# GpSimd's trip turned: two w1 pieces split between the output scatters of the expert before

### What is the reference?

```python
def _moe_ref(x, w_gate, w1, w2):           # x: 3072 x 512, w1: 8 x 512 x 1024, w2: 8 x 1024 x 512
    ...                                    # greedy assignment: assigned[token] = expert, 384 tokens each
    for e in range(E):
        mask = assigned == e
        h = np.maximum(x[mask] @ w1[e], 0.0)
        out[mask] = h @ w2[e]
    return out

def _moe2_ref(x, w_in, w_out, alpha):      # w_in: 512 x 2048, w_out: 2048 x 512
    h = x @ w_in
    g = np.maximum(h, 0.0) + alpha * np.minimum(h, 0.0)
    return g @ w_out
```

### Which lines change?

GpSimd subtracts w1 piece 2 of the next expert ahead of the first scatter and piece 3 between the first and the second; the last trip is written out by itself and keeps the scatters together. ScalarE takes the high parts of pieces 2 and 3 ahead of the Relu of slices 0 and 1 instead of behind it. SyncE waits for the landing of the scatters behind the later loads of the next trip instead of ahead of them; its first trip is written out too.

```diff
--- before.py
+++ after.py
@@ -846,15 +846,21 @@
                     load_w1(r, e, 3)
 
                 first_loads(0)
-                with sp.Fori(0, NE) as r:
+                def later_loads(r):
                     e = sp.value_load(estar[0:1, 0:1], min_val=0, max_val=NE - 1)
                     for c in range(2, FC):
                         if c + 2 < FC:
                             load_w1(r, e, c + 2)
                         load_w2(r, e, c)
+
+                later_loads(0)
+                first_loads(1)
+                with sp.Fori(1, NE) as r:
+                    later_loads(r)
+                    sp.wait_ge(t_sc, 16 * CT * r)
+                    sp.sem_inc(t_free, 1)
                     first_loads(r + 1)
-                    sp.wait_ge(t_sc, 16 * CT * (r + 1))
-                    sp.sem_inc(t_free, 1)
+                sp.wait_ge(t_sc, 16 * CT * NE)
                 for n in range(2):
                     sp.wait_ge(t_ld1[n], 16 * (FC // 2 * NE + 2))
 
@@ -892,9 +898,16 @@
                 split_w1(0, 1)
                 split_w2(0, 0)
                 split_w2(0, 1)
-                with pool.Fori(0, NE) as r:
-                    split_w1(r, 2)
-                    split_w1(r, 3)
+                split_w1(0, 2)
+                split_w1(0, 3)
+
+                def store_rows(r, c):
+                    pool.wait_ge(t_o[c % 2], r + 2 if c % 2 else 2 * r + 3 + c // 2)
+                    pool.sem_inc(t_hold[0], 1)
+                    pool.indirect_dma_start(out, bass.IndirectOffsetOnAxis(ap=idx_now[:, c:c + 1], axis=0), osb[:, c, :], None,
+                                            bounds_check=N - 1, oob_is_err=False).then_inc(t_sc, 16)
+
+                def trip(r, last):
                     for c in range(2, FC):
                         if c + 2 < FC:
                             split_w1(r, c + 2)
@@ -908,12 +921,19 @@
                         if GATHER <= s < GATHER + 4:
                             (split_w1, split_w1, split_w2, split_w2)[s - GATHER](r + 1, (s - GATHER) % 2)
                     pool.wait_ge(t_now, r + 1)
-                    for c in (0, 2, 1):
-
-                        pool.wait_ge(t_o[c % 2], r + 2 if c % 2 else 2 * r + 3 + c // 2)
-                        pool.sem_inc(t_hold[0], 1)
-                        pool.indirect_dma_start(out, bass.IndirectOffsetOnAxis(ap=idx_now[:, c:c + 1], axis=0), osb[:, c, :], None,
-                                                bounds_check=N - 1, oob_is_err=False).then_inc(t_sc, 16)
+                    if last:
+                        for c in (0, 2, 1):
+                            store_rows(r, c)
+                    else:
+                        split_w1(r + 1, 2)
+                        store_rows(r, 0)
+                        split_w1(r + 1, 3)
+                        store_rows(r, 2)
+                        store_rows(r, 1)
+
+                with pool.Fori(0, NE - 1) as r:
+                    trip(r, False)
+                trip(NE - 1, True)
 
             @block.scalar
             def _(act):
@@ -947,10 +967,12 @@
                                 act.activation(yT[0][:, d, :], psY[d][:, 0:CAP], ACT.Copy).then_inc(t_yh, 1)
                         if what == "h":
                             act.wait_ge(t_h, SLOTS * r + s + 1)
+                        if what == "h" and s < 2:
+                            hi_w1(r, s + 2)
                         if what == "h" and s < FC:
                             act.wait_ge(t_y, used(r, s - 3))
                             act.activation(hT[0][:, s % 3, :], psH[s % 2][:, 0:CAP], ACT.Relu).then_inc(t_hh, 1)
-                            if s + 2 < FC:
+                            if 4 <= s + 2 < FC:
                                 hi_w1(r, s + 2)
                         elif what == "h":
                             g = s - FC
```

### Where does the old version spend its time?

One profiled execution on the slowest core, in us unless ns is written; L12 is line 12 of the kernel. 1 busy time (PEld: TensorE's weight loads), 2 busy tenths in 40 slices (PEclk: granted clock), 3 DMA queues, 4 the chain that ended last, 5 costly groups with the idle time before them and its releaser, 6 DMA issues.

```text
span 1142.8 us, 22381 instructions
## 1 busy us (share of the span) xinstructions
PE 1073.5 (94%) x7479; PEld 944.1 (83%) x7479; DVE 605.4 (53%) x1939; ACT 467.9 (41%) x1137; POOL 431.2 (38%) x422
## 2 busy tenths in 40 slices
PE   5999999339999999999999999999999999999997
PEld 4888787229888988898889888988888898889886
DVE  6887877564462446344534544454356344634462
ACT  4777777013334333433343343324332433243323
POOL 3767300034226422542353245324522452254225
PEclk9999999559999999999999999999999999999999
DMA  5888653023012301220221113011301130123012
GB/s 128 208 226 218 177 143 98 12 83 93 1 38 74 92 0 39 86 76 0 64 92 46 30 48 106 19 37 46 110 9 37 46 117 3 37 64 101 0 37 73
DMA packets 135615, 83.22 MB, mean 73 GB/s; under 512 B 83920, under 2 KB 118736, under 8 KB 135568
## 3 DMA queue, kind: packets, MB, share of 16 engines
q1 hardware_dynamic: 128928, 60.86, 19.7%
q0 software_dynamic: 6640, 21.76, 6.2%
HBM read 70.02 MB, written 12.58 MB: 72 GB/s over the span
## 4 chain that ended last, share of the span: by engine, by line
PE 74%; issue 2%; POOL 2%; DVE 2%; ACT 0%; POOLq 0%; DMA 0%; DVEq 0%
PE b_bank L1271 25%; PE b_bank L1273 22%; PE b_bank L1272 22%; POOL out_dram L915 1%; PE b_bank L1266 1%; POOL w_lo L875 1%; PE b_bank L1250 1%; PE b_bank L1246 1%; PE b_bank L1236 1%; PE b_bank L1253 0%; PE b_bank L1224 0%; ACT x_gathered L974 0%; DVE onehot L1063 0%; DVE onehot L1041 0%; DMA x_gathered<-x_rows,idx_next 0%
## 5 line engine op out<-in xcount | busy, mean ns | idle before, releaser
L907 POOL TENSOR_TENSOR hT_lo<-g,hT_hi 128x384 fp32r<-128x384 f32 x128 | 130.2, 1017 | 377.9 <-ACT hT_hi L962 377.7
L1205 DVE SCALAR_TENSOR_TENSOR g<-neg,minus_slope,g 128x384 f32<-128x384 f32 x128 | 80.3, 627 | 197.2 <-ACT neg L959 197.2
L1271 PE MATMUL b_bank<-yT_hi,wi_hi 128*128 128x384 f32 x512 | 178.8, 349 | 0.0
L1273 PE MATMUL b_bank<-yT_hi,wi_lo 128*128 128x384 f32 x512 | 172.3, 337 | 0.0
L1272 PE MATMUL b_bank<-yT_lo,wi_hi 128*128 128x384 f32 x512 | 171.9, 336 | 0.0
L1271 PE MATMUL b_bank<-wo_hi,hT_hi 128*128 128x512 f32 x384 | 155.1, 404 | 0.0
L1272 PE MATMUL b_bank<-wo_lo,hT_hi 128*128 128x512 f32 x384 | 151.2, 394 | 0.0
L1273 PE MATMUL b_bank<-wo_hi,hT_lo 128*128 128x512 f32 x384 | 151.2, 394 | 0.0
L958 ACT ACTIVATE g<-b_bank 128x384 f32<-128x384 f32 x128 | 62.9, 491 | 209.8 <-PE b_bank L1273 209.8
L875 POOL TENSOR_TENSOR w_lo<-w_stage,w_hi 128x512 fp32r<-128x512 f32 x66 | 85.0, 1288 | 89.2 <-ACT w_hi L923 88.8
L962 ACT ACTIVATE hT_hi<-g 128x384 fp32r<-128x384 f32 x128 | 67.2, 525 | 120.7 <-DVE g L1205 120.7
(11 more groups left out here) (184 smaller groups left out, 2069.3 us busy)
## 6 DMA issues: line engine op xcount, KB each, us to landing
w_stage<-in_moe_w_dram SPq DMA_DIRECT2D x134, 256.0 KB, 2.8
arena<-in_q_dram SPq DMA_DIRECT2D x24, 256.0 KB, 3.3
arena<-in_k_dram SPq DMA_DIRECT2D x24, 256.0 KB, 4.3
arena<-in_v_dram SPq DMA_DIRECT2D x24, 256.0 KB, 3.9
x_rows<-arena SPq DMA_DIRECT2D x24, 256.0 KB, 2.7
stage<-in_moe_w_in_dram POOLq DMA_DIRECT2D x16, 256.0 KB, 4.4
stage<-in_moe_w_out_dram POOLq DMA_DIRECT2D x16, 256.0 KB, 4.3
arena<-in_v_dram SPq DMA_DIRECT2D x16, 32.0 KB, 2.3
```

Of the source, the lines that this page charges most:

```text
L907: pool.tensor_tensor(hT[1][:, s % 3, :], g32[:, s % 2, :], hT[0][:, s % 3, :].bitcast(F32), ALU.subtract).then_inc(t_gr, 1)
L1205: dve.scalar_tensor_tensor(g32[:, s % 2, :], neg[:], minus_slope[:, g:g + 1], g32[:, s % 2, :], ALU.mult, ALU.add).then_inc(t_ga, 1)
L1271: pe.matmul(dst, stat[0], mov[0], start=first, stop=False)
L1273: return pe.matmul(dst, stat[1], mov[0], start=False, stop=last_)
```

### What were the times without the change?

| | |
|---|---|
| time, median of three | 1144.86 us |
| the profiled execution: its own time, its span | 1144.79 us, 1142.8 us |
| granted TensorE clock, mean | 0.974 |
| busy: TensorE, VectorE, ScalarE, GpSimd | 94%, 53%, 41%, 38% |
| distance of the turns (last scatters of two trips, 698.37 and 808.15 us) | 109.8 us |
| one output scatter on GpSimd (L915), median | 0.995 us, 24 of them |
| one w1 low part on GpSimd (L875), median | 1.285 us, 66 of them |

### What did the forecast say?

TensorE, busy 94% of the span, was taken as the bound at the expert turn. Removing about 0.57 us at seven turns gives 4.0 us, less 0 to 0.2 us a turn given back: 1141.0 us, within 1139.8 to 1143.4.

### Faster or slower?

Change in run time: -0.32%.

The changed kernel takes 1140.97 us (median of 12 runs, 1139.91 to 1142.9), the kernel before in the same comparison 1144.54 us (1143.44 to 1145.7). The ratio is 0.9968, 95% interval 0.9961 to 0.9976: 3.6 us or 0.32% faster. The profiled execution has a span of 1139.3 us, against 1142.8 us before.

A forecast was written before the change was run, and what follows sets the result against it.

The forecast's parts named there:

- The bound and the size: At the expert turn, TensorE's wait for the third w1 piece's low part nearly goes: about 0.57 us at seven turns, 4.0 us.
- The time itself: Whole kernel: 1141.0 us predicted, within 1139.8 to 1143.4; chance of faster 0.76, the same 0.17.
- The scatters come later and nobody misses them: GpSimd's scatters move some microseconds later, where nobody waits for their rows until the next gather; the end is not lengthened.
- The router work given back: Both Relus on ScalarE, and with them VectorE's router work, come 0.62 us later; 0 to 0.2 us a turn may come back.
- The way to slower: VectorE's router work, delayed and stretched, makes TensorE wait 0.9 us at each turn, giving 1147 us; chance of slower 0.07.

### Why was the prediction right?

The kernel became faster because TensorE no longer waits, at the turn from one expert to the next, for the low part of the third w1 piece (piece 2) behind GpSimd's third output scatter: the distance from its small router product to the third slice, which needs that piece, fell from 0.78 to 0.25 us, at seven turns 3.7 us, and the median fell by 3.6 us. With GpSimd's old order alone put back, nothing of the gain was left (1144.64 against 1145.23 us, ratio 1.0, interval 0.9991 to 1.0009).

Point by point:

- *The bound and the size.* The prediction took the wait at 0.6 us a turn from the view of waits, and 0.57 us of it as recoverable, 4.0 us. The mechanism held and the term was slightly too large: one trip became 0.51 us shorter (109.75 to 109.24 us). TensorE goes on 0.25 us after the small product began, where about 0.2 us were forecast: the new chain has two handovers in it, 0.08 us from ScalarE to GpSimd and 0.13 us on to TensorE, and the prediction's times, rounded to 0.1 us, leave a little less for them. TensorE still stands for 0.14 us that the view of waits no longer lists. The trace's listed wait of 0.6 us was smaller than the real hold-up of 0.67 us, too: the free distance behind the small product is 0.11 us, not its whole duration of 0.18 us.
- *The time itself.* The forecast was 1141.0 us, and 1140.97 us came out. That it fits to 0.03 us is luck: the forecast was a gain of 3.9 us from 1144.86 us, the measured one is 3.6 us from 1144.54 us, and the two differences cancel.
- *Which part carries it.* The prediction added both engines' new orders into one sum without splitting it. The runs split it. GpSimd's order with the old order on ScalarE gains 1.5 us (1143.74 against 1145.23 us); the early high part with GpSimd's old order gains nothing; both together 3.6 us. They are two steps of one chain, and ScalarE's earlier high part pays only when the scatter behind it is out of the way. Of the scatters only the third was in the way: with two of them put back ahead of the low part the kernel took 1141.51 us, a ratio of 0.9966.
- *The scatters come later and nobody misses them.* This held: no wait of TensorE for them appears, and the last trip's end is unchanged (third scatter 1.30 us after the second in both traces). The low part of the fourth piece was done 2.62 us behind the small product, and its slice began 4.70 us behind it. Two things the prediction did not name. The moved scatters now share the time with the weight loads and take longer to land, 4.9 us from issue in the median instead of 2.7 us. And SyncE's wait for their landing had to move behind the loads: with it left where it was, the kernel took 1188.02 us (one run).
- *The router work given back.* The prediction moved VectorE's router work 0.6 us later in the turn with the Relu and allowed 0 to 0.2 us a turn for it. This step was wrong, if harmless. The work ended 3.92 us after the small product began, against 3.84 us before, only 0.08 us later, and 0.62 us before TensorE wanted it. Two things made it so. The Relu of the second slice began 0.45 us later than before, not 0.62 us (0.64 us behind the small product instead of 0.19 us): operations on ScalarE overlap, so that it begins 0.54 us after the high part, and the high part begins 0.09 us sooner behind the product than the Relu had. The remaining delay is taken up by VectorE's operation on a single column of keys, which GpSimd's subtraction holds up: before and after, it ends with that subtraction, and this moved by only 0.06 us (from 2.56 to 2.62 us behind the product). Timeline of the kernel before, GpSimd and VectorE:

```profile
920.79 1.29 POOL L875 TENSOR_TENSOR w_lo<-w_stage,w_hi 128x512 fp32r<-128x512 f32 x1 [0.62 <-ACT w_hi L923]
...
921.46 0.64 DVE L1074 TENSOR_TENSOR key<-key,sign 128x1 int32<-128x1 int32 x1
```

  The operation has two inputs in SBUF, and the subtraction reads SBUF too. It took 0.64 us and ended within 0.02 us of the subtraction, which had 0.62 us left when it began. In the kernel after, it took 0.27 us, with 0.25 us left. With ScalarE's old order put back it fell together with almost a whole subtraction, 1.03 us of it, and took 1.06 us:

```profile
921.02 1.29 POOL L881 TENSOR_TENSOR w_lo<-w_stage,w_hi 128x512 fp32r<-128x512 f32 x1
...
921.28 1.06 DVE L1094 TENSOR_TENSOR key<-key,sign 128x1 int32<-128x1 int32 x1
```

  With GpSimd's old order put back the subtraction was over 0.27 us before it, and it took 0.16 us. The Trainium skill says the same of this pair ("SBUF — State Buffer", section "SBUF: two separate sides"): the port pair that VectorE and GpSimd share is an exclusive lock, held for a whole instruction, also against a VectorE operation with two SBUF inputs where GpSimd's operation reads SBUF. The traces agree, and the operations on one SBUF input beside the subtraction kept their 0.15 us.
- *The way to slower* was that the late Relu and a stretch by GpSimd's moved subtraction delay the router work until TensorE waits 0.9 us for it at each turn. It did not come about. The stretch is real, but it became shorter, 0.27 us instead of 0.64 us, and 0.62 us of room were left.

### What carries over to other kernels?

When a wait ends on an in-order engine, ask which single instruction ahead of it still runs when its input is ready; only that one has to move, and the rest can stay. Then look at the producer of that input as well: here its earlier start was worth nothing alone and 0.34 us a turn once the scatter was out of the way. And when work is moved later, look for every wait on its completion: here a load queue that waited for the moved scatters turned a gain of 3.6 us into a loss of 43 us when it was left in place.

### What did the runs show of the hardware?

- With SyncE's wait left in place, TensorE stood for 5.03 us at one turn, and its granted clock fell: 1.00 (2.4 GHz) before the idle stretch and in its first part, 0.50 (the 1.2 GHz level) from 963 to 969 us, from 965 us on while it was fully busy again, with 7 matmuls from 966 to 968 us, and 1.00 again from 970 us on. The kernel's mean clock was 0.959 instead of 0.976. The loss was 47 us against the changed kernel, 6.7 us a turn. In the mean of the seven turns 4.7 us of it are the wait. The other 2.0 us are found in the stretch behind it, which took 11.36 us instead of 9.33 us at this turn without a further wait of TensorE; the 4.5 us of work from 964.48 to about 969 us at half the clock would account for up to 2.3 us. That the clock makes up this part is argued from these rows; no run took it apart. The Trainium skill describes this ("TensorE: Matmul & The Clock Gate", Part 1): the array runs at half rate after it has been idle and returns to full rate once it has been busy again. The granted clocks given here agree. In this kernel, an expectation of a wait of 5 us has to carry this second term.
- A VectorE operation on 128 x 1 elements with two inputs in SBUF took from 0.16 to 1.06 us with what GpSimd did beside it. It ended 0.02 to 0.03 us after GpSimd's 128x512 subtraction whenever one was under way: 0.27, 0.64 and 1.06 us with 0.25, 0.62 and 1.03 us of the subtraction left, and 0.16 us with none.
- An output scatter landed 2.7 us after its issue in the median before, and 4.9 us after it (5.8 us at most) once the scatters went out beside the weight loads. With two of the three scatters put back ahead of the low part the median was 2.8 us and the time the same, so the slower landing cost this kernel nothing that shows.
